# Four chunks to a tile instead of three, with a second raw chunk at the start of the first MLP

**Profiler page.** One profiled execution on the slowest core, in us unless ns is written; L12 is line 12 of the kernel. 1 busy time (PEld: TensorE's weight loads), 2 busy tenths in 40 slices (PEclk: granted clock), 3 DMA queues, 4 the chain that ended last, 5 costly groups with the idle time before them and its releaser, 6 DMA issues.

```text
span 932.6 us, 16599 instructions
## 1 busy us (share of the span) xinstructions
PE 915.5 (98%) x6326; PEld 888.8 (95%) x6326; DVE 522.3 (56%) x995; ACT 441.2 (47%) x912; POOL 121.5 (13%) x99
## 2 busy tenths in 40 slices
PE   7899999999999999999999999999999999999996
PEld 4799999999999999999999999999999999999996
DVE  5899866666666666666447743434343433434332
ACT  3676655555555455545457633333333333333332
POOL 4544221111121211111003300000000000000000
PEclk9999999999999999999999999999999999999999
DMA  9542422321422323212034500001010101010000
GB/s 364 211 143 96 118 73 68 92 71 64 143 83 61 100 67 94 67 68 64 5 89 133 153 1 29 23 1 51 1 52 1 51 1 52 1 52 1 26 1 28
DMA packets 37828, 65.18 MB, mean 70 GB/s; under 512 B 2992, under 2 KB 26480, under 8 KB 37744
## 3 DMA queue, kind: packets, MB, share of 16 engines
q1 hardware_dynamic: 37744, 64.07, 21.3%
HBM read 52.36 MB, written 9.44 MB: 66 GB/s over the span
## 4 chain that ended last, share of the span: by engine, by line
PE 95%; DMA 2%; SPq 1%; DVE 1%; issue 1%; ACT 0%; DVEq 0%; ACTq 0%
PE acc L961 43%; PE hid L934 42%; PE att L906 3%; PE att L879 2%; PE att L895 2%; DMA rkw<-in_rkw 2%; PE att L916 1%; PE acc L957 1%; PE att L866 1%; SPq L362 0%; PE hid L929 0%; DVE suffix L657 0%; PE acc L929 0%; ACT w_hi L522 0%; ACT squares L541 0%
## 5 line engine op out<-in xcount | busy, mean ns | idle before, releaser
L934 PE MATMUL hid<-x_r,w_hi 128*128 128x384 f32 (+1 forms) x1536 | 383.4, 331 | 0.0
L934 PEld LDWEIGHTS hid<-x_r,w_hi 128*128 128x128 f32 x1536 | 274.8, 188 | 0.1
L961 PE MATMUL acc<-g_hi,w_hi 128*128 128x384 f32 (+1 forms) x768 | 260.1, 339 | 0.0
L961 PE MATMUL acc<-g_lo,w_hi 128*128 128x384 f32 (+1 forms) x768 | 254.3, 331 | 0.0
L934 PE MATMUL hid<-x_r,w_raw_r 128*128 128x384 f32 (+1 forms) x768 | 254.3, 331 | 0.0
L961 PE MATMUL acc<-g_hi,w_raw_r 128*128 128x384 f32 (+1 forms) x768 | 254.3, 331 | 0.0
L766 DVE TENSOR_TENSOR g_lo<-act_r,g_hi 128x384 fp32r<-128x384 f32 (+1 forms) x256 | 152.4, 595 | 77.1 <-ACT g_hi L569 76.9
L569 ACT ACTIVATE g_hi<-act_r 128x384 fp32r<-128x384 f32 (+1 forms) x256 | 132.4, 517 | 126.8 <-DVE act_r L760 73.1
L760 DVE TENSOR_TENSOR act_r<-hid,act_r 128x384 f32<-128x384 f32 x128 | 71.4, 558 | 164.7 <-ACT act_r L595 164.5
L961 PEld LDWEIGHTS acc<-g_hi,w_hi 128*128 128x128 f32 x768 | 144.3, 188 | 4.4 <-issue 0.7
L595 ACT ACTIVATE act_r<-hid 128x384 f32<-128x384 f32 x128 | 63.0, 492 | 179.0 <-PE hid L934 178.9
(11 more groups left out here) (76 smaller groups left out, 568.4 us busy)
## 6 DMA issues: line engine op xcount, KB each, us to landing
rkw<-in_rkw SPq DMA_DIRECT2D x23, 770.5 KB, 4.6
vv<-in_v SPq DMA_DIRECT2D x24, 640.0 KB, 4.3
w_raw<-in_weights SPq DMA_DIRECT2D x32, 384.0 KB, 5.3
x_scratch<-acc_out SPq DMA_DIRECT2D x24, 192.0 KB, 2.5
rkw<-x_scratch SPq DMA_DIRECT2D x24, 192.0 KB, 3.5
out<-acc_out SPq DMA_DIRECT2D x7, 576.0 KB, 3.3
x_r<-x_r SPq DMA_DIRECT2D x46, 48.0 KB, 2.6
out<-acc_out SPq DMA_DIRECT2D x3, 192.0 KB, 1.9
```

Of the source, the lines that this page charges most:

```text
L934: last = nc.tensor.matmul(h, w, x[:, kc, part, 0:t.width], start=kc == 0 and n == 0, stop=kc == KC - 1 and n == 2)
L961: last = nc.tensor.matmul(acc, w, g[:, f % WR, 0:t.width], start=f == 0 and n == 0, stop=f == FS - 1 and n == 2)
```

**Starting point.**

| | before |
|---|---|
| median of 3 runs | 934.93 us (934.91 to 936.2) |
| profiled execution | 934.21 us, its span 932.6 us |
| TensorE busy | 915.5 us (98%), 6326 records |
| TensorE weight loads | 888.8 us (95%), overlapped |
| VectorE busy | 522.3 us (56%) |
| ScalarE busy | 441.2 us (47%) |
| GpSimd busy | 121.5 us (13%) |
| chain that ended last, TensorE's share | 95% |
| granted TensorE clock, mean | 0.998 |

**Reference program.**

```python
for t in range(S):                       # S = 768; state is (B, H, 48, 48)
    cur = einsum('bhd,bhe->bhde', u * k[t], v[t])
    y[t] = einsum('bhd,bhde->bhe', r[t], state + cur)
    state = w[t][..., None] * state + einsum('bhd,bhe->bhde', k[t], v[t])
x = y.transpose(0, 2, 1, 3).reshape(3072, 384)
h = x @ w_in1                            # 384 x 2048
x = where(h >= 1, h, where(h <= -1, 0, (h + 1)**2 / 4)) @ w_out1
h = x @ w_in2
out = (h * sigmoid(1.702 * h)) @ w_out2
```

**Change tried.**

`CPT`, the chunks in a full tile, goes from 3 to 4, so that a full tile has 512 columns; the second MLP has 6 tiles instead of 8. The first MLP still has nine tiles, of 1, 1, 2, 3, 3, 3, 3, 4, 4 chunks instead of 1, 2 and seven times 3, and the first two are raw. `FINISH` is spread by the size of the next tile. The steps in which weight slices are split move: the low halves start at step 20 instead of 4, as two raw tiles need the float32 form. Two stages of the attention on VectorE, `scores` and `add_own`, stand a little later between two `FINISH` steps. The scratch tensor `x1_scratch`, which only the fallback path uses, is laid out by chunks.

```diff
--- before.py
+++ after.py
@@ -12,10 +12,9 @@
 NJ = H // 2
 C = 128
 CW = C + 1
-CPT = 3
+CPT = 4
 N = CPT * C
 TILES = B * S // N
-TPB = S // N
 CHUNKS = B * S // C
 CPB = S // C
 KC = DM // P
@@ -49,8 +48,8 @@
         return self.index * FS + f
 
 
-FIRST_SIZES = (1, 2) + (CPT,) * 7
-RAW_TILES = 1
+FIRST_SIZES = (1, 1, 2, 3, 3, 3, 3, 4, 4)
+RAW_TILES = 2
 
 
 def main_tiles():
@@ -68,7 +67,8 @@
 
 
 
-FINISH = [-1, 5, 12] + [FS * t + f for t in range(RAW_TILES, len(FIRST_SIZES) - 1) for f in (1, 6, 11)]
+SPREAD = {1: (8,), 2: (3, 11), 3: (1, 6, 11), 4: (0, 4, 8, 12)}
+FINISH = [-1] + [FS * t + f for t in range(len(FIRST_SIZES) - 1) for f in SPREAD[FIRST_SIZES[t + 1]]]
 
 
 def between(c, share):
@@ -107,7 +107,7 @@
 
 
 def build(nc, rkw_in, v_in, u_in, v_first_in, weights_in, out):
-    x1_dram = nc.dram_tensor("x1_scratch", (TILES, P, KC * N), F32, kind="Internal").ap()
+    x1_dram = nc.dram_tensor("x1_scratch", (CHUNKS, P, KC, C), F32, kind="Internal").ap()
     x2_dram = nc.dram_tensor("x2_scratch", (CHUNKS, P, KC, C), F32, kind="Internal").ap()
 
     with ExitStack() as ctx:
@@ -193,15 +193,15 @@
 
             def raw_place(s):
 
-                return (5, 2, 4, 3, 1, 0)[(raws * FS - 1 - s) % 6]
+                return (7, 3, 5, 4, 1, 0)[(raws * FS - 1 - s) % 6]
 
             def slot_hi_at(n):
 
-                return 3 + n * 26 // FS if chunked else n - CPT
+                return 4 + n * 27 // FS if chunked else n - CPT
 
             def slot_lo_at(n):
 
-                return 4 + n * 26 // FS if chunked else n - CPT
+                return FS + 4 + n * 3 // 2 if chunked else n - CPT
 
             def second_slot_at(n):
 
@@ -395,9 +395,8 @@
                         wait(sp, load_hi_done, loads[t.index] - 1)
                         wait(sp, load_lo_done, loads[t.index] - 1)
                         if t.mlp == 0:
-                            src = x1_dram[t.first // CPT].rearrange("p (m n) -> p m n", m=KC)
-                            for m in range(KC):
-                                sp.dma_start(x_in[:, m, :], src[:, m, :]).then_inc(x_loaded, 16)
+                            for k in range(CPT):
+                                sp.dma_start(x_in[:, :, k * C:(k + 1) * C], x1_dram[t.first + k]).then_inc(x_loaded, 16)
                             return
                         wait(sp, stored, 16 * stores[max(i.index for i in tiles if i.mlp == 0 and i.first < t.first + CPT) + 1])
                         for k in range(CPT):
@@ -796,8 +795,8 @@
                                   ("result_lo", lambda c: FINISH[c] + 1, range(raw_chunks, CHUNKS)),
                                   ("own", lambda c: between(c, 0.38), range(1, CHUNKS)),
                                   ("suffix", lambda c: between(c - 1, 0.38), range(2, CHUNKS)),
-                                  ("scores", lambda c: between(c, 0.56), range(1, CHUNKS)),
-                                  ("add_own", lambda c: between(c, 0.75), range(1, CHUNKS)),
+                                  ("scores", lambda c: between(c, 0.65), range(1, CHUNKS)),
+                                  ("add_own", lambda c: between(c, 0.8), range(1, CHUNKS)),
                                   ("queries", lambda c: FINISH[c - 1], range(2, CHUNKS)))
 
                     if chunked:
@@ -1056,8 +1055,8 @@
                                          ).then_inc(inputs_loaded, 16)
 
                             sp.wait_ge(y_kept, (g + 1) * C)
-                            dst = x1_dram[bass.ds(b * TPB + c // CPT, 1)].rearrange("o p (m n) -> (o p) m n", m=KC)
-                            to = slice((c % CPT) * C, (c % CPT + 1) * C)
+                            dst = x1_dram[bass.ds(g, 1)].rearrange("o p m n -> (o p) m n")
+                            to = slice(0, C)
                             for hh in range(2):
                                 o = hh * HP
                                 for j in range(KC):
```

**Estimate beforehand.** TensorE was taken to bound the kernel from about 100 us on: 7.4 + 2.4 - 6.4 - 0.4 = 3 us less, plus 1.5 us of recovered stall, gave 930.4 us, between 927 and 935.

**Effect.** New time over old: 0.9932, so faster.

The changed kernel takes 928.62 us (median of 4 runs, 928.6 to 928.8) against 934.92 us before: 6.3 us less, a ratio of 0.9932 with a 95% interval from 0.9915 to 0.9949. The profiled execution took 928.6 us, its span is 927.0 us (932.6 before).

What follows compares the result with a forecast made beforehand.

Steps and rivals of the forecast that it cites:

- The prediction's sum: Second MLP: 24 chunks x 288 x 1.07 ns from 512-column matmuls give 7.4 us back.
- The price of the second raw chunk: Second raw tile: 192 matmul records at 120 ns take 23 us against 16.7 in a tile of three, 6.4 lost.
- The recovered stall at the start: Start of the first MLP: three chunks of attention have 32 steps, not two in 16; 1.5 us recovered.
- The two wide tiles: Last two tiles of the first MLP: 8 chunks in 512-column tiles give 2.4 us back.
- No new wait in the wide tiles: Wide tiles: VectorE's attention work comes every four, longer steps, so no new wait was expected.
- The last store: End of the kernel: the last store grows by a third, about 0.4 us lost.
- The slowdown that the prediction held possible: ScalarE and VectorE latency sets raw steps: second raw tile stalls some 6 us more, wide tiles wait; 938 us; slower 0.11.

**Why the prediction was right, and where a term was off.**

The forecast was 930.4 us (927 to 935), faster, on the ground that TensorE's matmul stream sets the time and a 512-column matmul costs less per column than a 384-column one. Measured were 928.62 us, 6.3 us faster than 934.92. The direction and the cause were right; the forecast gain of 4.5 us was 1.8 short. The terms below are read from two profiled executions, whose spans differ by 5.6 us, 1.1 more than the forecast; the other 0.7 us are there because the one of the kernel before took 934.21 us and its median is 934.92.

**The main cause: every matmul has a fixed cost, and the second MLP now has 1728 of them instead of 2304.** A tile is the group of chunks, 128 columns each, that one matmul serves: four chunks now, three before. Matmuls of 256, 384 and 512 columns follow each other at 120, 173.3 and 226.7 ns: 53.3 ns per 128 columns and 13.3 ns for each matmul, so a chunk costs 56.7 instead of 57.8 ns per weight tile. From the two traces the second MLP takes 7.7 us less, which is 576 matmuls at 13.3 ns. What the 13.3 ns consist of no run here shows. With 512-column tiles in the second MLP alone the kernel took 927.24 us against 935.01, 7.8 us less; with the other part alone (the new tiles and schedule of the first MLP, second MLP in 384-column tiles) it took 936.18, 1.2 us more. The prediction's sum had 7.4 us here, from a 512-column distance of 227 ns estimated on the line through the other two. The Trainium skill, TensorE: Matmul & The Clock Gate, section Back-to-back issue gap, gives N / 2.4 + 2.5 ns at N columns for what it calls the isolated gap between matmuls. The traces agree with the slope (0.417 ns a column) but show 13.3 ns, not 2.5, where each float32r matmul has a weight tile of its own. By the page's constant the second MLP would have gained 1.4 us, an estimate that the measurement rules out.

**A rival, weight loads as the bound, doesn't hold.** Their recorded time is 188 ns and, with 384 columns a matmul, fills a 50 us window of the second MLP. In the kernel before, a group of loads, and a window (length, busy of TensorE, of its loads, of VectorE, ScalarE, GpSimd; clock, DMA):

```profile
L934 PEld LDWEIGHTS hid<-x_r,w_hi 128*128 128x128 f32 x577 | 104.2, 188 | 0.0
```

```profile
850.00:900.00 50.00, 50.00 (x290) 50.00 (x290) 18.32 (x33) 17.16 (x35) 0.00 (x0) 1.00 0.03 13
```

But matmuls of 256 columns, each with the same kind of load, follow each other every 120 ns, so a load's recorded length isn't its cost in the stream; at 512 columns it fills 41 of 50 us, and the distances stay on the same line.

**The price of the second raw chunk was put too high.** A raw chunk is multiplied by float32 weights as they are, in one matmul of two records a weight tile instead of three float32r matmuls. The prediction took 120 ns for a raw record, by subtracting one recorded duration from the busy time of a group of six, and came to 6.4 us more than for the same chunk, not raw, in a tile of three. The chain shows six raw records in 0.67 us, 111.7 ns each: 192 of them are 21.4 us against 16.6, 4.8 us lost. This is the largest miss, 1.6 us; no run put the raw chunk alone in or out, so it rests on these distances. The error was to take a mean over groups for the distance of starts: beside the groups of 0.67 us there are some of 0.86 and 0.94 us, at the edges of attention blocks and waits.

**The recovered stall at the start was put too high.** The prediction gave 1.5 us to having three chunks of attention in 32 raw steps instead of two in 16. TensorE's waits for the gate, the activation between `up` and `down`, did fall from 3.3 to 0.9 us in the raw tiles. But two new waits for operands of the attention matmuls came in. TensorE waited 1.6 us at 20 us for ScalarE's `k_nat`, ahead of the first waits for the gate. And VectorE fell behind in the tile of two chunks (it is busy for all 4 us from 108 to 112), so that TensorE waited 1.6 us for `a_sb`. The listed waits are 7.5 us before and 7.1 after. The two wide tiles give 2.6 us (8 chunks x 288 x 1.11 ns; the prediction wrote 2.4, where its own factors make 2.5). The first MLP's +1.3 us less 4.8 for the raw chunk and plus 2.6 for the wide tiles leaves 0.9 us recovered. That is a remainder, not a measurement.

**No new wait in the wide tiles, as foreseen.** TensorE is busy for all 50 us of each window from 150 us on. The last store was put at 0.4 us more; the stretch from the last matmul to the end, which is the copy out and that store, is 0.8 longer. In all: -7.7 - 2.6 + 4.8 - 0.9 + 0.8 = -5.6 us, the difference of the spans, which closes because the 0.9 is what was left. The stall and the end missed by 1.0 us the other way from the raw chunk, so the forecast is nearer than its terms, and that part is luck.

**The slowdown that the prediction held possible didn't come.** It had the second raw tile stall by some 6 us more because latency through ScalarE and VectorE sets raw steps. In the changed kernel TensorE is busy for all but 1.7 of the 52 us from 24 to 76, and raw groups follow each other at 0.67 us for most of that. Still, the raw chunk is a loss: with one raw chunk and three wide tiles instead of two in the first MLP the kernel took 924.56 us, 4.1 under the changed one. By the terms above 4.8 of that is the raw chunk and 1.3 the four more chunks in wide tiles, less the 0.9 recovered, which makes 5.2. The profiled executions are 4.7 us apart; the rest wasn't traced.

**What to carry to other kernels.**

Where TensorE is full, count matmuls and not only columns: read the distance of starts at two widths from the trace, and the line through them priced a third width to within a nanosecond (227 forecast, 226.7 measured). Take that distance from back-to-back groups of the chain, not from a mean busy time, which also holds waits. A change of several parts should be split by stretch before it is kept: here one half brought 7.8 us, more than the whole gain, and the other half alone cost 1.2.

**What was unexpected of the hardware.**

**VectorE is held up by GpSimd.** VectorE's and GpSimd's timelines in the changed kernel, in the stretch that ends in the 1.6 us wait for `a_sb`:

```profile
94.53 1.76 DVE L765 TENSOR_TENSOR g_lo<-act_r,g_hi 128x256 fp32r<-128x256 f32 x1
...
103.70 0.41 DVE L765 TENSOR_TENSOR g_lo<-act_r,g_hi 128x256 fp32r<-128x256 f32 x1
...
105.55 1.69 DVE L765 TENSOR_TENSOR g_lo<-act_r,g_hi 128x256 fp32r<-128x256 f32 x1
```

```profile
94.20 1.81 POOL L459 TENSOR_TENSOR w_raw_r<-w_raw,w_hi 128x768 fp32r<-128x768 f32 x1
...
105.12 1.84 POOL L459 TENSOR_TENSOR w_raw_r<-w_raw,w_hi 128x768 fp32r<-128x768 f32 x1
```

The same 256-column subtraction takes 0.41 us, and 1.69 us when it starts while GpSimd works on a weight slice (105.12 to 106.96); it ends 0.28 us behind GpSimd's. The one at 94.53 us ends 0.28 us behind GpSimd's too. The Trainium skill, SBUF — State Buffer, section Who interferes with whom, says that a VectorE instruction with two inputs in SBUF, the on-chip memory, contends with a GpSimd instruction that reads SBUF, and that what they contend for is an exclusive lock; these rows agree. So splitting weight slices on GpSimd is not free while VectorE is short of time: the slice from 105.12 us cost it 1.3 us.

**The clock can fall at a thin start.** With one raw chunk at the start, three wide tiles in the first MLP and two VectorE stages placed late, TensorE was busy for 1.34 of the 4 us from 22 us on. In its profiled execution the granted clock fell before 26 us and was 0.50 (1.2 GHz) from 26 to 28, so that three groups of six raw records took 3.85 us. With the two stages placed early for the first chunks, TensorE was busy for 1.28 us of the same stretch, the clock stayed at 1.00 from 22 to 28, and the three groups took 2.33. The two levels are those that the Trainium skill names in TensorE: Matmul & The Clock Gate, section What's actually happening. The kernel before is as thin there, busy for 1.19 us, and kept 1.00. So much the same thinness went with a fall in one profiled execution and not in two others; what decides it these runs don't show. The changed kernel is busy for 3.15 of those 4 us.
